# Loading the rounded copy of the first weight piece by DMA as well, and only subtracting on GpSimd

**Trace summary.** One profiled execution on the slowest core, in us unless ns is written; L12 is line 12 of the kernel. 1 busy time (PEld: TensorE's weight loads), 2 busy tenths in 40 slices (PEclk: granted clock), 3 DMA queues, 4 the chain that ended last, 5 costly groups with the idle time before them and its releaser, 6 DMA issues.

```text
span 901.1 us, 15584 instructions
## 1 busy us (share of the span) xinstructions
PE 883.5 (98%) x5262; PEld 792.4 (88%) x5263; DVE 494.5 (55%) x984; ACT 275.7 (31%) x566; POOL 318.2 (35%) x281
## 2 busy tenths in 40 slices
PE   8999999999999999999999999999999999999996
PEld 7999999888888888888888988998898898898886
DVE  5687888754665653745447427715804833752430
ACT  3233323222322322343343133224225314421320
POOL 6678888637775453866300000010010010000001
PEclk9999999999999999999999999999999999999999
DMA  7694545254986483885310100010010010000000
GB/s 281 201 327 157 188 149 186 78 189 104 300 291 209 134 294 81 295 284 167 104 36 1 53 17 0 25 45 0 0 70 0 0 61 9 0 18 18 0 9 27
DMA packets 41263, 99.29 MB, mean 110 GB/s; under 512 B 5833, under 2 KB 23505, under 8 KB 41233
## 3 DMA queue, kind: packets, MB, share of 16 engines
q0 software_dynamic: 19184, 52.92, 17.4%
q1 hardware_dynamic: 19872, 42.84, 14.7%
q10 hardware_dynamic: 2176, 3.15, 1.0%
HBM read 82.55 MB, written 16.34 MB: 110 GB/s over the span
## 4 chain that ended last, share of the span: by engine, by line
PE 42%; issue 41%; DMA 6%; POOL 5%; DVE 3%; ACT 1%; POOLq 0%; SPq 0%; DVEq 0%; ACTq 0%
PE bank L1333 9%; PE bank L1180 5%; PE bank L1182 5%; PE bank L1181 5%; PE bank L1289 4%; PE bank L1286 3%; DMA out<-Ob,tok_u 3%; POOL meta L597 2%; PE bank L1264 2%; PE bank L1340 2%; DMA W_high<-in_moe_w 2%; PE bank L1277 2%; POOL out L621 2%; PE bank L1206 1%; PE bank L1223 1%
## 5 line engine op out<-in xcount | busy, mean ns | idle before, releaser
L621 POOL DMA_INDIRECT out<-Ob,tok_u x24 | 23.6, 984 | 434.8 <-ACT Ob L775 434.8
L1150 DVE TENSOR_TENSOR tt<-bank,hf 128x512 f32<-128x512 f32 x72 | 49.8, 691 | 197.1 <-ACT hf L759 196.4
L1180 PE MATMUL bank<-XFH,GU_high 128*128 128x512 f32 x396 | 154.0, 389 | 0.0
L1181 PE MATMUL bank<-XFL,GU_high 128*128 128x512 f32 x396 | 154.0, 389 | 0.0
L1182 PE MATMUL bank<-XFH,GU_low 128*128 128x512 f32 x396 | 154.0, 389 | 0.0
L1182 PE MATMUL bank<-WOH,HTL 128*128 128x384 f32 x288 | 96.3, 334 | 0.0
L1180 PE MATMUL bank<-WOH,HTH 128*128 128x384 f32 x288 | 96.3, 334 | 0.0
L1181 PE MATMUL bank<-WOL,HTH 128*128 128x384 f32 x288 | 96.2, 334 | 0.0
L514 POOL TENSOR_TENSOR W_low<-W_raw,W_high 128x1536 fp32r<-128x1536 f32 (+2 forms) x24 | 84.3, 3517 | 24.4 <-DMA W_high<-in_moe_w 23.3
L761 ACT CAST HTH<-hf 128x512 fp32r<-128x512 f32 x72 | 44.7, 621 | 155.5 <-DVE hf L1156 155.5
L1181 PEld LDWEIGHTS bank<-XFL,GU_high 128*128 128x128 f32 x396 | 74.3, 188 | 15.4
(11 more groups left out here) (230 smaller groups left out, 1744.1 us busy)
## 6 DMA issues: line engine op xcount, KB each, us to landing
tok<-in_rkv SPq DMA_DIRECT2D x26, 576.0 KB, 4.0
W_raw<-in_moe_w POOLq DMA_DIRECT2D x12, 768.0 KB, 13.1
W_high<-in_moe_w POOLq DMA_DIRECT2D x12, 768.0 KB, 15.0
Rt<-in_r_t SPq DMA_DIRECT2D x26, 256.0 KB, 4.4
W_raw<-in_moe_w POOLq DMA_DIRECT2D x6, 1024.0 KB, 7.7
W_high<-in_moe_w POOLq DMA_DIRECT2D x6, 1024.0 KB, 10.2
xr<-x_sorted SPq DMA_DIRECT2D x28, 192.0 KB, 5.2
y_sorted<-y_out SPq DMA_DIRECT2D x27, 192.0 KB, 4.2
```

What stands on the lines that cost most here:

```text
L621: pool.indirect_dma_start(out=out, out_offset=bass.IndirectOffsetOnAxis(ap=tok_u[:, row_tile:row_tile + 1], axis=0), in_=Ob[:, t % 2, :], ...
L1150: dve.tensor_tensor(tt[:, :], bank[f % 2][:, :], hf[:, f % 2, :], ALU.mult)\
L1180: pe.matmul(dst, lh, rh, start=first, stop=False)
L1181: pe.matmul(dst, lh, rl, start=False, stop=False)
```

**Old kernel.**

| what | value |
|---|---|
| median of 3 runs | 900.6 us (900.1 to 900.99) |
| the profiled execution: its time, its span | 902.69 us, 901.1 us |
| PE busy | 883.5 us (98% of the span) |
| PE weight loads busy (overlap PE) | 792.4 us (88%) |
| DVE busy | 494.5 us (55%) |
| ACT busy | 275.7 us (31%) |
| POOL busy | 318.2 us (35%) |
| software DMA queue (issued by GpSimd) | 52.92 MB, 17.4% of 16 DMA engines' span |
| granted TensorE clock | 0.997 of full speed |

**Reference program.**

```python
# attention: B, H, S, D = 4, 8, 768, 48
for t in range(S):
    cur = einsum('bhd,bhe->bhde', u * k[t], v[t])
    y[t] = einsum('bhd,bhde->bhe', r[t], state + cur)
    state = w * state + einsum('bhd,bhe->bhde', k[t], v[t])
# experts: x is (3072, 384), w1[e] is (384, 1024), w2[e] is (1024, 384)
expert_idx = argmax(normed(x) @ normed(expert_emb).T / tau)
for e in range(8):
    h = maximum(x[mask] @ w1[e], 0)
    out[mask] = gate_w[mask] * (h @ w2[e])
# gated unit: w_gate, w_val are (384, 1536), w_out is (1536, 384)
xn = x / rms(x) * rms_g
g = xn @ w_gate
out = (g * sigmoid(g) * (xn @ w_val)) @ w_out
```

**Patch.** In all splits of this kind (experts 2 to 7, and the output weights) piece 0 is treated as the others are: its raw part and its high part are both loaded, GpSimd waits for both, and only subtracts. The rounding on GpSimd and its semaphore are gone. Piece 0 holds 512 KB of an expert's weights, and 576 KB of the output weights.

```diff
-            rounded = (1, 2, 3)
-
             def split_pieces(k, before, pieces, loaded, whole):
                 for m, (src, raw, high, _) in enumerate(pieces):
                     pool.dma_start(raw, src).then_inc(loaded[m], 16)
-                    if m in rounded:
-                        pool.dma_start(high, src).then_inc(loaded[m], 16)
+                    pool.dma_start(high, src).then_inc(loaded[m], 16)
                 n = len(pieces) * (k + before)
                 for m, (_, raw, high, low) in enumerate(pieces):
-                    if m in rounded:
-                        wait_alone(pool, loaded[m], 32 * (k + 1))
-                    else:
-                        wait_alone(pool, loaded[m], 16 * (k + 1))
-                        pool.tensor_copy(high, raw).then_inc(s_wh, 1)
-                        wait_alone(pool, s_wh, (len(pieces) - len(rounded)) * (k + before)
-                                   + [i for i in range(len(pieces)) if i not in rounded].index(m) + 1)
+                    wait_alone(pool, loaded[m], 32 * (k + 1))
                     pool.tensor_tensor(low, raw, high, ALU.subtract).then_inc(s_wl, 1)
                 wait_alone(pool, s_wl, n + len(pieces))
                 pool.sem_inc(whole, 1)
```

More of the change, by code:

```diff
@@ L265, in attention_moe_glu_kernel @@
         s_woi = [sem(f"s_woi{i}") for i in range(PIECES)]
-        s_wh = sem("s_wh")
         s_wl = sem("s_wl")
```

**After the run.** About level: a run takes 0.38% more time than it did.

The changed kernel takes 904.3 us in the median of 6 runs (903.65 to 905.09), beside 900.8 us for 6 runs of the kernel before (899.32 to 902.57): a ratio of 1.0038, with a 95% interval of 1.0025 to 1.0051. It is 3.5 us slower (2.3 to 4.6 us by the interval), and 0.4 us above the upper end of the predicted range.

The account below looks back on a forecast made before the run. TensorE was taken to bound the expert stage, already waiting for expert 2's release: 900.6 us plus 1.5 us for the later release and 0.2 us for token rows gave 902.3 us, 8 times in 10 between 901.3 and 903.9 us.

Parts of the forecast that it names:

- the rounding that went was worth nothing: GpSimd's split of expert 2: dropping the 1.04 us rounding and 0.19 us behind it brings nothing, as 2.49 us idle follow.
- the bytes move the release by about 1.5 us: Split of expert 2: 512 KB more ahead of its last landing, at 3072 KB in 9.06 us, take 1.5 us.
- the other experts had room: Later experts' splits: GpSimd idled at least 4.67 us before it could load again, so they have room.
- the rival by which they would lose another 1.5 us: Token rows, caught behind added bytes where TensorE waited 1.4 us: 903.8 us; slower by over 0.2% given 0.44.
- the sum, 900.6 + 1.5 + 0.2 = 902.3 us: Whole kernel: 900.6 us, plus 1.5 us for expert 2's later release and 0.2 us for token rows.
- the 1.5 us of the later release: Expert stage: TensorE already waits for expert 2's release, so its 1.5 us delay all goes to the end.
- 0.2 us for token rows: Expert stage: token rows share the transfers and already cost TensorE 2.0 us in two waits; 0.2 us added.
- The wait of 0.4 us for expert 2: TensorE, 190 to 450 us: its only wait for a weight release, 0.4 us before a first product of an expert.

**Why the prediction was too low: the release was sized well, the sum that followed from it was not.**

**The main cause.** The change is slower because the high part of the first piece adds 512 KB to the loads that expert 2 waits for, so that expert 2 is released later, and TensorE was already waiting for that release. The number that shows it: with six of GpSimd's scatters moved behind later work, so that expert 2 is released 6 to 7 us before TensorE needs it, the changed kernel took 899.92 us and the kernel before 900.05 us; without that room the changed kernel was 3.5 us slower (2.3 to 4.6), and 4.1 us slower (2.9 to 5.3) when it was run again. All the added bytes are loaded in both cases. The later release by itself, made in the kernel before without an added byte (1.9 us later), cost 2.0 us (1.1 to 2.9).

**Right: the rounding that went was worth nothing.** It took 1.04 us of GpSimd, which then idled 2.49 us for a landing in any case. After the change it idles 3.87 us there.

**Right: the bytes move the release by about 1.5 us.** This was worked out from 3072 KB that came in within 9.06 us. From first issue to last subtraction the split of expert 2 took 26.5 us in each of four traces of the changed kernel, and 25.4, 24.6, 25.5 and 25.0 us (mean 25.1) in four traces of kernels that load this piece once: 1.4 us more. (With the second load for expert 2 alone it took 27.4 us, with all second loads and room for the release 26.2 us.) The wait itself grew by about as much, from 0.4 to 1.9 us. For such a load issued by GpSimd the Trainium skill ("DMA: Bandwidth & Descriptors", section "Anatomy of one DMA — SWDGE (gpsimd) path") gives the moving of bytes as their number divided by 436e9 per second; by that an estimate for 512 KB is 1.2 us, and the traces' 1.4 us agrees roughly, with other transfers in flight.

**Right: the other experts had room, and token rows did not suffer in the traces.** TensorE waited 1.7 us for token rows in the first trace after, against 2.0 us before; the rival by which they would lose another 1.5 us did not happen there. From the first product of expert 2 to the end of the expert stage it took 197.3 to 197.7 us in four traces of the changed kernel, and 197.7 us in the kernel before, so the later experts' added bytes cost nothing in this stage.

**Wrong: the sum, 900.6 + 1.5 + 0.2 = 902.3 us.** The step that failed is the size of what reaches the end: the 1.5 us of the later release ("TensorE was already waiting, so all of that goes to the end") and 0.2 us for token rows, 1.7 us where 3.5 us were measured. In the expert stage of the traces 1.5 us is about right: the expert stage took 268.2 to 268.4 us in four traces of the changed kernel, mean 268.3, and 267.3, 267.2 and 266.1 us, mean 266.9, in three that load the first piece of expert 2 once: some 1.4 us more. At an equal granted clock (the share of 2.4 GHz that TensorE was given) the price was 2.1 us: of the changed kernel's 13 runs with a recorded clock, the two at 0.998 took 902.80 and 902.45 us, mean 902.6 us, and the 36 runs of the kernel before at 0.998 or 0.999 have a mean of 900.5 us. Two runs are few; beside the 18 such runs of the kernel before on their own chips (mean 900.2 us) the price is 2.4 us. The rest of the loss goes with a lower clock, for which the sum had no term. Of those 13 runs 11 stood at 0.996 or below (mean 904.6 us), two of them at 0.994; of 63 runs of the kernel before 8 stood at 0.996 or below, and 27 at 0.997 or below (mean 901.7 us). The means over all of them, 904.3 and 901.0 us, differ by 3.3 us: 2.1 us at an equal clock, and some 1.2 us because the changed kernel ran so often at a lower one. The recorded clock is a mean over the execution with its idle end in it, so it counts half-clock stretches only roughly.

**The cause of the lower clock stays open.** Of the four traces of the changed kernel the two at 0.996 (903.65 and 904.24 us) have a half-clock stretch (TensorE at 1.2 and not 2.4 GHz) at 24 to 28 us, some 200 us ahead of the first changed load, and the two at 0.998 (902.80 and 902.45 us) have none before the idle end. So where a trace shows the lower clock, the later release of that execution did not bring it. No trace caught one of the two runs at 0.994.

**How a later release can be paid twice.** In the kernel before, with the release of expert 2 held back 1.9 us and no byte added, one trace shows TensorE waiting 2.51 us and then running at half clock from about 251 to 254 us; the same products took 1.5 us longer than in a trace without that stretch. This was one execution: over its 11 runs that kernel lost 2.0 us, about the delay itself. In four traces of the changed kernel the waits were 1.87, 2.75, 2.63 and 2.55 us, and none of them shows the stretch there, so this second price is not shown for the changed kernel. The Trainium skill ("Advanced Engine Details and Errata", section "Clock Domains") says that the array's clock is gated to 1.2 GHz when the engine is idle; the granted clock of 0.50 behind one wait agrees, though it came some 1.5 us after TensorE had begun to work again. The waits of 2.55 to 2.75 us that were followed by 1.00 show that a gap of this size does not always do it.

**The base was read from one execution.** The wait of 0.4 us for expert 2 was taken from a single trace, whose execution took 902.69 us and held a half-clock stretch of its own between 24 and 28 us (granted clock 0.57). Other traces that load this piece once have 1.8 us for that wait, or hardly any. What moves is also TensorE: in the traces with a wait it came to the release 68.0 to 69.2 us after the start of the expert stage, while the first product behind the wait came at 70.7 to 71.0 us in all four traces of the changed kernel. On average the room for the release was worth 0.9 to 2.5 us to the kernel before (ratio 0.9972 to 0.9990), so the release was a standing cost, not a near miss of 0.4 us.

**What stays open.** With the second load for expert 2 alone the kernel was 1.0 to 2.8 us slower, and with it for experts 3 to 7 and the output weights alone 0.3 to 2.0 us slower. The second part has no place in the expert stage of its trace, which took 267.2 us, as the kernel before. Behind this stage, six traces that load the output weights twice take 453.9 to 454.1 us, and five that load them once 453.8 to 454.0 us: at most 0.3 us. With room for the release the two parts together cost nothing by the medians (0.1 us less) and 0.7 us by the ratios. Whether the bytes of the later experts have a small price of their own, or the comparison with a spread of some 3 us between runs put it there, is not settled. Nor is why the changed kernel's runs stood at 0.996 or below more often (11 of 13) than those with the late release alone or with room for the release (3 of 11 each).

**What to carry to other kernels.**

Before work is traded for bytes, look at what the engine does right behind that work: if it then idles for a transfer, the work was free, and added bytes may not be. Where the bounding engine waits for a release, whatever makes the release later is paid in full (here 2.0 us for 1.9 us), and a half-clock stretch may follow. The work that stands ahead of that release may be worth more than the work inside it: moving 6 of 24 scatters behind it brought 0.9 to 2.5 us. Where single executions differ by 3 us, take the size of a wait from several traces before it goes into a sum.

**What the runs showed of the hardware that was not expected.**

Executions of the same program differed by a stretch of half clock on TensorE at about 24.5 to 27.6 us, present in some and absent in others: granted clock 0.57 to 0.66 or 1.00 between 24 and 28 us, with TensorE busy without a break from 14 us on. The expert stage began at 179.6 to 181.1 us in the five traces with it and at 178.3 to 178.7 us in the six without; all eleven are of this kernel or a variant of it whose edit takes effect only after 200 us.
